# Three instructions moved earlier on VectorE and ScalarE in a recurrent-attention kernel

**Profiler page.** How to read it: one execution, slowest core, us unless ns; L and a number is a source line. 1 busy time by engine, 2 the same in 40 slices (tenths; PEclk the granted TensorE clock), 3 DMA queues, 4 the chain that set the end, 5 groups by cost and what they waited for, 6 DMA issues and landing times. The chain is left out here.

```text
span 1039.6 us, 27669 instructions
## 1 busy us (share of the span) xinstructions
PE 972.4 (94%) x10476; PEld 836.8 (80%) x10477; DVE 597.7 (57%) x1709; ACT 537.3 (52%) x898; POOL 245.6 (24%) x237
## 2 busy tenths in 40 slices
PE   4799999988989879999999999998999999999997
PEld 2476667666767666999999999998898989898986
DVE  5489999989899786465565565666522121212120
ACT  6688998888888740455455454454421212221211
POOL 2144344333444311510110100000121222221212
PEclk9679898999898998999999999999999999999999
DMA  9514554436442207640340430300000000000000
GB/s 182 100 37 91 109 109 96 99 78 124 90 90 49 60 27 261 234 146 16 144 139 21 144 121 1 122 0 0 1 20 12 24 8 24 8 26 6 32 0 31
DMA packets 172052, 74.88 MB, mean 72 GB/s; under 512 B 152864, under 2 KB 165280, under 8 KB 171936
## 3 DMA queue, kind: packets, MB, share of 16 engines
q1 hardware_dynamic: 165408, 59.15, 22.6%
q0 software_dynamic: 3072, 9.44, 2.7%
q10 hardware_dynamic: 3456, 4.72, 1.2%
HBM read 63.86 MB, written 9.44 MB: 71 GB/s over the span
## 5 line engine op out<-in xcount | busy, mean ns | idle before, releaser
L1266 PE MATMUL B<-xT,W 128*128 x1488 | 171.4, 275 | 1.1 <-ACT xT L1067 1.0
L1266 PEld LDWEIGHTS B<-xT,W 128*128 128x128 f32 x1488 | 169.1, 192 | 1.6 <-issue 1.6
L1183 DVE TENSOR_TENSOR W2l<-W,W2h 128x768 fp32r<-128x768 f32 x124 | 113.2, 955 | 36.8 <-ACT W2h L1087 35.9
L1456 PE MATMUL L<-zT,high 128*128 128x512 f32 x324 | 126.8, 391 | 2.6 <-DVE low L1412 2.6
L1456 PE MATMUL L<-zT_low,high 128*128 128x512 f32 x324 | 126.9, 392 | 0.0
L1456 PE MATMUL L<-zT,low 128*128 128x512 f32 x324 | 126.7, 391 | 0.0
L1087 ACT ACTIVATE W2h<-W 128x768 fp32r x124 | 104.7, 847 | 34.1 <-PE B L1284 31.7
L1364 POOL TENSOR_TENSOR h_low<-h_full,hz 128x512 fp32r<-128x512 f32 x36 | 46.4, 1289 | 314.2 <-ACT hz L1397 314.2
L704 DVE SCALAR_TENSOR_TENSOR M<-M,fac,KV 96x48 f32<-96x48 f32 x576 | 104.7, 254 | 2.7 <-PE KV L850 2.6
L1397 ACT ACTIVATE hz<-h_full 128x512 fp32r<-128x512 f32 x36 | 22.8, 632 | 149.4 <-DVE h_full L1435 149.4
L1429 DVE TENSOR_TENSOR m<-L,m 128x512 f32<-128x512 f32 x36 | 24.9, 691 | 130.3 <-PE L L1456 130.3
(11 more groups left out here) (181 smaller groups left out, 1982.2 us busy)
## 6 DMA issues: line engine op xcount, KB each, us to landing
W<-in_moe_w SPq DMA_DIRECT2D x16, 1536.0 KB, 10.2
are<-in_a_re SPq DMA_DIRECT2D x12, 384.0 KB, 4.4
aim<-in_a_im SPq DMA_DIRECT2D x12, 384.0 KB, 5.5
qin<-in_q SPq DMA_DIRECT2D x24, 192.0 KB, 3.1
kin<-in_k SPq DMA_DIRECT2D x24, 192.0 KB, 3.6
vin<-in_v SPq DMA_DIRECT2D x24, 192.0 KB, 3.3
vblk<-in_v SPq DMA_DIRECT2D x96, 48.0 KB, 2.3
attention_rows<-ysb ACTq DMA_DIRECT2D x24, 192.0 KB, 3.2
```

The source lines that it names most:

```text
L1183: nc.vector.tensor_tensor(W2l[:, g], w2raw[:, bass.ds(base + g * GC, GC)], W2h[:, g], ALU.subtract).then_inc(s["w2_low_ok"], 1)
L1266: ins = nc.tensor.matmul(banks[2 * p + half][:, j % 4 * P:(j % 4 + 1) * P], W1[:, w, c * FF + j * P:c * FF + (j + 1) * P], xf[:, bass.ds(x ...
L1456: ins = nc.tensor.matmul(out_, stationary(a_, c), moving(b_, c), start=(c == 0 and k == 0), stop=(c == count - 1 and k == 2))
```

**Timings so far.**

| what | value |
|---|---|
| time, median of 3 runs | 1038.62 us (1035.15 to 1039.80) |
| profiled execution, its own time | 1041.36 us |
| its span | 1039.6 us |
| TensorE busy, mean granted clock | 972.4 us (94%), 0.957 |
| VectorE busy | 597.7 us (57%) |
| ScalarE busy | 537.3 us (52%) |
| GpSimd busy | 245.6 us (24%) |

**Reference program.**

```python
mag = np.sqrt(a_re * a_re + a_im * a_im)
scale = np.minimum(mag, 0.999) / (mag + 1e-06)
a_re_n, a_im_n = (a_re * scale, a_im * scale)
for t in range(S):
    ar, ai = (a_re_n[:, :, t, :, None], a_im_n[:, :, t, :, None])
    new_re = ar * S_re - ai * S_im
    new_im = ar * S_im + ai * S_re
    kv = np.einsum('bhd,bhe->bhde', k[:, :, t], v[:, :, t])
    S_re, S_im = (new_re + kv, new_im)
    y[:, :, t] = np.einsum('bhd,bhde->bhe', q[:, :, t], S_re)
x = attn_out.transpose(0, 2, 1, 3).reshape(B * S, H * D)
# layer 1: each row goes to the expert (of 8) of its largest logit
out[mask] = gate_w[mask, None] * eom[mask, e, None] * (np.maximum(x[mask] @ w1[e], 0.0) @ w2[e])
# layer 2
h = np.maximum(np.maximum(x @ w1, x @ w2), x @ w3)
return h @ w_out
```

**Patch.** Three moves; no instruction is taken out, and all the arithmetic stays. (1) VectorE's `log_ratio` in stage 3 comes directly behind the rotated keys of the following group and ahead of `reduced`, which waits for ScalarE's `whole`. (2) On even steps ScalarE loads the table `trig_and_small` by an explicit instruction directly behind the absolute value (`cos_ready`), ahead of the copy of the output rows, rather than behind it. (3) In stage 0 the load of the table of logarithms stands behind the copy of the rows `xT` rather than ahead of it.

```diff
                 if g % 2 == 1:
-                    if n < NG:
+                    if n < NG and stage != 0:
                         nc.scalar.preload_act_table_set("natural_log_exp_and_others")
                     if n >= 5 and (n - 5) // 2 < NT:
                         wait(act, s["xt_ok"], rows_before(i, g, 1))
                         wait(act, s["lg_ok"], rows_before(i, g, -1))
                         nc.scalar.activation(xT[:, ((g - 1) // 2) % 2], (TQ if last_rows(i, g) else PH)[:, 0:DM], ACT.Copy).then_inc(s["xt_out"], 1)
+                    if stage == 0:
+                        nc.scalar.preload_act_table_set("natural_log_exp_and_others")
                     if stage == 2:
...
                     if batch:
                         steps_out(*batch)
                         cos_ready(*batch)
+                        nc.scalar.preload_act_table_set("trig_and_small")
                     if n >= 3 and n - 3 < NG:
                         y_rows(i, g)
...
                 if ahead:
                     rotated(*following)
+                if stage == 3:
+                    log_ratio(*hf[:2])
                 if batch:
                     reduced(*batch)
...
                 if prep and g % 2 == 0:
                     carried_keys(i, g)
-                if stage == 3:
-                    log_ratio(*hf[:2])
                 if prep:
                     across(i, g)
```

**Predicted.** Only attention counts, its four-step period occurring 12 times, with ScalarE the engine everybody waits for at stage 3's end. Gains of 8.2 us (stage 3) and 1 us (stage 1), about -9 us, give 1029.5 us, range 1024.5 to 1035.0.

**Effect.** About level: a run takes 0.4% more time than it did.

The changed kernel takes 1042.41 us (median of 20 runs, 1036.55 to 1050.57) against 1039.49 us of the kernel before (median of 20): a ratio of 1.004, 95% interval 1.0023 to 1.0057. The forecast was 1029.5 us. The profiled execution took 1041.03 us.

The account below looks back on a forecast made before the run.

Parts of the forecast that it names:

- early xT: Stage 0: TensorE's phases can begin up to 0.99 us sooner, but ScalarE is behind TensorE there, so counted as zero.
- The sine table load hidden in the wait for Y: Stage 3, ScalarE: loading during the 0.68 us wait for TensorE's Y removes that wait, 12 x 0.68 = 8.2 us.
- The stage 1 part: Stage 1, ScalarE: 0.24 us wait for Y, partly lost again waiting for TensorE; between 0 and 2.9 us, taken as 1.
- The log difference: Stage 3, VectorE: 0.95 us fits into 1.59 us of waiting for `whole`; by itself it brings nothing.
- without a gap of ScalarE's making: Stages 1 and 2: TensorE runs through with no gap caused by ScalarE, which later stands 0.92 us for it.
- The rival that the prediction named: Stage 1: output rows' copy up to 1.04 us later holds up TensorE, 12.5 us against 8.2, 1043 us; slower: chance 0.06.

**Why the prediction was wrong.**

The main cause: early xT, which the prediction counted as zero, cost about 10 us beside the other two moves, by way of TensorE's clock. With the xT copy put back behind the table load, and the other two moves kept, the kernel took 1032.3 us, 0.76% less than before, at a median granted clock of 0.9605; with all three moves it took 1042.4 us, 0.4% more than before, at 0.945.

- The sine table load hidden in the wait for Y, forecast at 0.68 us per stage 3 and up to 0.24 us per stage 1, 8.2 us and something over: right in mechanism, and near in size. ScalarE's waits for Y shrank from 12.7 to 4.9 us between 66 and 360 us. Like periods of four steps compared, one shrank from 28.69 to 27.80 us (0.66 us of it in stage 3), another from 28.38 to 27.72 us (0.43 us in stage 3). The stage 1 part, which was discounted to 1 of 2.9 us, came nearly in full, with 0.22 to 0.23 us.
- The log difference, forecast to bring nothing by itself: not measured alone. It does fit into VectorE's wait for `whole`. Unforeseen was that it runs at the same time as GpSimd's faded queries, which then take 1.24 us instead of 0.59 us. With it put back late, and the other two moves kept, the kernel took 1039.1 us, a ratio to before of 0.999 (0.9959 to 1.0021) against 1.004 (1.0023 to 1.0057) with it: a cost of some 3 us by the medians and 0.5% by the ratios, whose intervals almost touch. It is not the main cause, as the kernel of 1032.3 us has it too.
- The early xT, "ScalarE is behind TensorE in stage 0, so I count zero": the step that failed. The move alone did leave the time as it was (1.000, 0.9978 to 1.0022). But the prediction took TensorE to run through stages 1 and 2 without a gap of ScalarE's making, and the kernel before has one: at the start of stage 1 TensorE stands for `tail`, exponentials that ScalarE makes, 6.9 us in 11 waits of up to 0.8 us between 66 and 360 us. With early xT TensorE runs through stage 0 without its stand of up to 1.2 us for xT, finishes earlier, and stands for `tail` 11.6 us in 10 waits of up to 1.45 us. In the trace with all three moves the granted clock fell from 2.4 to 1.2 GHz behind each of the six stands of 1.43 to 1.45 us. In three it fell within 0.6 us of the stand's end and stayed low for some 10 us; TensorE was then late for ScalarE's first copies, stages 1 and 2 took up to 8.45 and 8.06 us instead of 7.19 and 6.16, and the period 30.8 us instead of 27.7 to 27.8. In the other three it fell more than 3 us behind the stand, and the period was not longer.
- That the stand is the carrier, rather than ScalarE's order or a busier TensorE, is shown by filling it: one product of 1.12 us, whose result is overwritten, at the start of each stage 1 of the changed kernel, and the time fell to 1031.5 us, 0.63% below the kernel before, at a median clock of 0.9585 (0.957 for the kernel before on the same chip). An empty wait for ScalarE's `grow`, added ahead of the phases of stage 0 instead, gave a stand of up to 2.1 us there and no gain over the kernel before (0.9998, 0.9965 to 1.0032, clock 0.948); with a product put into it the kernel took 1035.8 us (0.9955, 0.9929 to 0.998, clock 0.9555). The Trainium skill, on the page "TensorE: Matmul & The Clock Gate", Part 1, says that TensorE is throttled by default and that activity releases it; these runs agree in direction, 0.945 without and 0.9585 with the useless product, each beside its own runs of the kernel before.
- The rival that the prediction named, TensorE held up by the later copy of the rows, did not happen: no wait of TensorE for that copy appears in its list of waits.

Open stays why early xT lowers the clock at no cost when it is the only move. Its clock was low too, 0.9475 against 0.952, and its stands for `tail` were as long, up to 1.5 us. The traces, one of each kernel, show a difference in the falls: the periods of 30.8 us, with the clock low for some 10 us, stand in the kernel with all three moves and in the one without the early log difference, three of ten in each, and neither in the kernel with early xT alone, where the longest took 29.98 us, nor in the one without early xT. So they go with early xT and the early sine load together; how the two bring the long falls about is not shown.

**What to carry to other kernels.**

When an engine's wait off the critical path is closed, ask where that idle time goes: on TensorE, two short stands joined into one longer one can lower the granted clock, and cost as much as a good move on the critical path brings. Price every part of a change that is made "because it can't hurt" by a run without it; here that run was 10 us faster. A product whose result nobody reads, put into a long stand of TensorE, is a cheap test of whether the clock is the carrier.

**What the runs showed of the hardware that was not expected.**

More work on TensorE made the kernel faster: 1.12 us of useless product in each stage 1, in place of a stand of up to 1.45 us, gave 1031.5 us instead of 1042.4 us. A fall of the clock has no fixed price: three that lasted some 10 us made their period 3 us longer, and three behind stands just as long, which came later and lasted less, made it no longer. Among the 20 runs of the changed kernel, time follows the clock: the five with 0.936 to 0.941 took 1042.9 to 1050.6 us, the three with 0.950 took 1036.6 to 1040.4 us. And one product of two tensors on VectorE (the log difference, 0.95 us) beside GpSimd's faded queries doubled the latter, from 0.59 to 1.24 us.
